# First product of the channel stage: seven half-length products per two unit blocks (one level of Strassen) in place of eight

**Profile.** One profiled execution on the slowest core, in us unless ns is written; L12 is line 12 of the kernel. 1 busy time (PEld: TensorE's weight loads), 2 busy tenths in 40 slices (PEclk: granted clock), 3 DMA queues, 4 the chain that ended last, 5 costly groups with the idle time before them and its releaser, 6 DMA issues.

```text
span 492.7 us, 7881 instructions
## 1 busy us (share of the span) xinstructions
PE 481.7 (98%) x3022; PEld 417.5 (85%) x3022; DVE 208.7 (42%) x530; ACT 176.8 (36%) x367; POOL 158.7 (32%) x164
## 2 busy tenths in 40 slices
PE   6899999999999999999999999999999999999997
PEld 4678888889888899998888998888888888888885
DVE  6778876876673347653221431131131211311312
ACT  5898776777763332113331331010001001100110
POOL 4554564544342779205023079930000000000000
PEclk8799999999999999999999999999999999999999
DMA  6664334432201433102002024400020000200002
GB/s 217 229 209 134 109 108 121 129 108 90 87 2 49 128 114 101 33 1 80 0 11 76 1 86 128 129 22 0 1 86 1 0 0 1 85 1 0 1 0 85
DMA packets 19624, 34.08 MB, mean 69 GB/s; under 512 B 2304, under 2 KB 5376, under 8 KB 19584
## 3 DMA queue, kind: packets, MB, share of 16 engines
q1 hardware_dynamic: 19440, 33.55, 21.8%
q10 hardware_dynamic: 144, 0.00, 0.0%
HBM read 30.39 MB, written 3.15 MB: 68 GB/s over the span
## 4 chain that ended last, share of the span: by engine, by line
PE 94%; DVE 2%; ACT 1%; DMA 1%; issue 1%; SPq 0%; DVEq 0%; ACTq 0%
PE bank L1016 26%; PE bank L1017 25%; PE bank L1018 25%; PE bank L1091 5%; PE bank L1055 4%; PE bank L1031 3%; PE bank L1032 2%; PE bank L1099 2%; PE bank L1071 1%; PE bank L1256 1%; DMA q_raw<-qT 1%; DVE masked L831 1%; DVE q_st L820 0%; ACT q_st L627 0%; PE bank L1063 0%
## 5 line engine op out<-in xcount | busy, mean ns | idle before, releaser
L1005 DVE SCALAR_TENSOR_TENSOR hch_lo<-bank,hch_hi 128x512 fp32r<-128x512 f32 x36 | 24.9, 692 | 153.8 <-ACT hch_hi L773 153.8
L773 ACT ACTIVATE hch_hi<-bank 128x512 fp32r<-128x512 f32 x36 | 21.5, 598 | 169.0 <-PE bank L1018 169.0
L652 ACT ACTIVATE probs<-masked,small 128x288 f32<-128x288 f32 (+1 forms) x96 | 49.0, 512 | 31.3 <-DVE small L831 29.4
L1018 PE MATMUL bank<-up_hi,wc_lo 128*128 128x512 f32 x144 | 56.0, 389 | 0.0
L1017 PE MATMUL bank<-up_lo,wc_hi 128*128 128x512 f32 x144 | 56.0, 389 | 0.0
L1016 PE MATMUL bank<-hch_hi,wc_hi 128*128 128x512 f32 x144 | 56.0, 389 | 0.0
L1017 PE MATMUL bank<-hch_lo,wc_hi 128*128 128x512 f32 x144 | 56.0, 389 | 0.0
L1016 PE MATMUL bank<-up_hi,wc_hi 128*128 128x512 f32 x144 | 56.0, 389 | 0.0
L1018 PE MATMUL bank<-hch_hi,wc_lo 128*128 128x512 f32 x144 | 56.0, 389 | 0.0
L831 DVE CUSTOM_DVE_ANT_0 masked<-bank,masks 128x288 f32<-128x288 f32 (+1 forms) x96 | 40.7, 426 | 22.3 <-PE bank L1032 19.8
L541 POOL TENSOR_TENSOR k_lo<-k_raw,k_hi 128x512 fp32r<-128x512 f32 x23 | 29.8, 1296 | 61.0 <-ACT k_hi L609 61.0
(11 more groups left out here) (128 smaller groups left out, 1020.8 us busy)
## 6 DMA issues: line engine op xcount, KB each, us to landing
stage<-w_c SPq DMA_DIRECT2D x24, 256.0 KB, 2.6
k_raw<-kT SPq DMA_DIRECT2D x23, 256.0 KB, 3.0
q_raw<-qT SPq DMA_DIRECT2D x23, 256.0 KB, 3.4
v_sl<-vL SPq DMA_DIRECT2D x12, 264.0 KB, 2.9
outT<-out_sb SPq DMA_DIRECT2D x11, 256.0 KB, 2.1
stage<-w_sp SPq DMA_DIRECT2D x12, 192.0 KB, 2.6
stage<-w_in SPq DMA_DIRECT2D x8, 256.0 KB, 4.0
stage<-w_out SPq DMA_DIRECT2D x4, 256.0 KB, 3.3
```

The costliest lines, as they stand in the source:

```text
L652: act.activation(probs[:, n % N_PROB, 0:w], masked[:, n % N_MASKED, 0:w], ACT.Exp, bias=least[:, n % 8:n % 8 + 1], scale=-1.0).then_inc(ex ...
L773: act.activation(hch_hi[:, u[2] % N_HCH, :], bank[:, :], ACT.Relu).then_inc(hi_ready, 1)
L1005: dve.scalar_tensor_tensor(out=hch_lo[:, f % N_HCH, :], in0=bank[:, :], scalar=0.0, in1=hch_hi[:, f % N_HCH, :], op0=ALU.max, op1=ALU.subt ...
L1018: return pe.matmul(out, a_lo, b_hi, start=False, stop=last, skip_group_check=skip)
```

**Starting point.**

- time, median of 3 (lowest to highest): 495.41 us (495.21 to 495.42)
- the profiled execution: time, span: 494.53 us, 492.7 us
- busy over the span: PE, PEld, DVE, ACT, POOL: 98%, 85%, 42%, 36%, 32%
- granted TensorE clock, stretches from 90 us on: 1.00
- 370 to 410 us: PE, DVE, ACT, POOL busy: 40.00, 7.94, 4.51, 0.00 us
- 290 to 370 us: PE, DVE, ACT, POOL busy: 80.00, 16.60, 10.13, 30.46 us
- ACT, one `hch_hi` of 512 columns; idle before all 36: 598 ns; 169.0 us
- DVE, one `hch_lo` of 512 columns; idle before all 36: 692 ns; 153.8 us
- DVE, one `out_sb` sum of 512 columns: 684 ns
- a 256 KB load of `w_c` into `stage`, issue to landing: 2.6 us

**Reference program.**

```python
x = np.ascontiguousarray(attn_out.transpose(0, 2, 1, 3)).reshape(B, S, H * D)
x = _moe_ref(x=x, **moe_kwargs)
...
xt = x.transpose(0, 2, 1)
h = np.maximum(xt @ w_tok1, 0.0) @ w_tok2
u = x + h.transpose(0, 2, 1)
h2 = np.maximum(u @ w_ch1, 0.0) @ w_ch2
return (u + h2).astype(np.float32)
```

**Patch.** Two neighbouring blocks of 128 hidden units, two halves of 512 channels and two halves of 256 tokens form a 2 by 2 block product for each chunk. It is made of seven products instead of eight (the form with shared sums), each of two channel blocks by three matmuls of 256 columns. GpSimd makes the four sums of weights from a second load of `w_c1` for each of the 18 pairs, ScalarE rounds them, GpSimd takes their low parts. VectorE makes the four sums of the input for each chunk. The products are joined by ScalarE (one copy) and VectorE (five sums) before Relu and the split. The high parts of the weights that are prepared in the channel stage move from GpSimd to ScalarE. A chunk's output buffer is doubled. `part1` makes four of the products, `part2` three; `channel_down` is unchanged in its arithmetic.

```diff
-        def channel_up_pieces(c, phase):
+
+        def channel_up_pieces(c, ks, phase, kind):
             cols = slice(512 * c, 512 * c + 512)
-            for k in range(KT):
-                piece(f"wc1_{c}", wc1_hi[:, k:k + 1, cols], wc1_lo[:, k:k + 1, cols], w_c1[:, k:k + 1, cols], phase)
+            for k in ks:
+                piece(f"wc1_{c}", wc1_hi[:, k:k + 1, cols], wc1_lo[:, k:k + 1, cols], w_c1[:, k:k + 1, cols], phase, kind)
 
         def channel_down_pieces(first, last):
             for f in range(first, last):
-                piece(f"wc2_{f}", wc2_hi[:, f:f + 1, :], wc2_lo[:, f:f + 1, :], w_c2[:, f:f + 1, :], PH_P)
-
-        channel_up_pieces(0, PH_Y)
-        channel_up_pieces(1, (ready, index[("p", 0, 1, KT - 1)] + 1))
-        channel_down_pieces(0, 3)
-        channel_up_pieces(2, PH_P)
-        channel_down_pieces(3, NF)
+                piece(f"wc2_{f}", wc2_hi[:, f:f + 1, :], wc2_lo[:, f:f + 1, :], w_c2[:, f:f + 1, :], PH_T, "late")
+
+        def sum_pieces(g):
+            p = g % NP
+            for k in range(2):
+                piece(f"sums{g}", sw_hi[g % 2][:, k], sw_lo[g % 2][:, k], w_c1[:, k:KT:2, 2 * P * p:2 * P * p + 2 * P], None, "sum")
+
+        channel_up_pieces(0, range(KT), PH_Y, "weight")
+        sum_pieces(0)
+        sum_pieces(1)
+        channel_up_pieces(1, range(KT), (ready, index[("p", 0, 1, KT - 1)] + 1), "weight")
+        channel_down_pieces(0, 4)
+        channel_up_pieces(2, (0, 1), PH_P, "late")
+        sum_pieces(2)
+        channel_down_pieces(4, 6)
+        sum_pieces(3)
+        channel_up_pieces(2, (2, 3), PH_P, "late")
+        channel_down_pieces(6, 8)
+        sum_pieces(4)
+        channel_down_pieces(8, 10)
+        sum_pieces(5)
+        channel_down_pieces(10, NF)
+        for g in range(6, N_PAIRS):
+            sum_pieces(g)
+        late_n = {n: i for i, n in enumerate(n for n, kind in enumerate(kinds) if kind == "late")}
+        weight_n = {n: i for i, n in enumerate(n for n, kind in enumerate(kinds) if kind == "weight")}
+        sum_at = {n: divmod(i, 2) for i, n in enumerate(n for n, kind in enumerate(kinds) if kind == "sum")}
...
+            def low_late(n):
+                hi, lo, _, _ = pieces[n]
+                pool.wait_ge(late_hi_ready, late_n[n] + 1)
+                pool.tensor_tensor(lo, staged(n), hi, ALU.subtract).then_inc(w_lo_ready, 1)
+
+            def sum_weights(n, g, k):
+                raw, out, i = staged(n), sw_raw[g % 2], 2 * g + k
+                a11, a21, a12, a22 = raw[:, 0, 0:P], raw[:, 0, P:2 * P], raw[:, 1, 0:P], raw[:, 1, P:2 * P]
+                pool.wait_ge(s_stage[n % 3], 16 * (n // 3 + 1))
+                if g >= 2:
+                    pool.wait_ge(part2_done, g - 1)
+                pool.tensor_tensor(out[:, k, 0, :], a21, a22, ALU.add).then_inc(sw_step, 1)
+                pool.tensor_tensor(out[:, k, 2, :], a11, a21, ALU.subtract).then_inc(sw_summed, 1)
+                pool.wait_ge(sw_step, 2 * i + 1)
+                pool.tensor_tensor(out[:, k, 1, :], out[:, k, 0, :], a11, ALU.subtract).then_inc(sw_step, 1)
+                pool.wait_ge(sw_step, 2 * i + 2)
+                pool.tensor_tensor(out[:, k, 3, :], a12, out[:, k, 1, :], ALU.subtract).then_inc(w_lo_ready, 1)
+
+            def low_sums(n, g, k):
+                hi, lo, _, _ = pieces[n]
+                pool.wait_ge(sw_high, 2 * g + k + 1)
+                pool.tensor_tensor(lo, sw_raw[g % 2][:, k], hi, ALU.subtract).then_inc(sw_ready, 1)
...
-                split_weight(n)
+                if kinds[n] == "weight":
+                    split_weight(n)
+                if kinds[n] == "late":
+                    low_late(n)
+                if kinds[n] == "sum":
+                    g, k = sum_at[n]
+                    sum_weights(n, g, k)
+                    if k:
+                        low_sums(n - 1, g, 0)
+                        low_sums(n, g, 1)
...
+            def late_high(n):
+                hi, _, _, phase = pieces[n]
+                act.wait_ge(s_stage[n % 3], 16 * (n // 3 + 1))
+                act.wait_ge(*phase)
+                act.activation(hi, staged(n), ACT.Copy).then_inc(late_hi_ready, 1)
+
+            def sums_high(n):
+                g, k = sum_at[n]
+                act.wait_ge(sw_summed, 2 * g + k + 1)
+                act.wait_ge(w_lo_ready, n + 1)
+                act.activation(sw_hi[g % 2][:, k], sw_raw[g % 2][:, k], ACT.Copy).then_inc(sw_high, 1)
+
+            def weights_until(name):
+                while waiting and waiting[0] < need[name]:
+                    n = waiting.pop(0)
+                    late_high(n) if kinds[n] == "late" else sums_high(n)
+
+            def input_sums_high(c, which):
+                act.wait_ge(t_summed, 4 * c + which.stop)
+                act.activation(t_hi[:, which], t_raw[:, which], ACT.Copy).then_inc(t_high, 1)
+
+            def copy_m1(g):
+                act.wait_ge(m14_done, g + 1)
+                act.activation(st[g % 2][:, 1, :], banks[2 * (g % 2)][:, 0:HC], ACT.Copy).then_inc(m1_copied, 1)
+
+            def hidden_high(g):
+                act.wait_ge(m2_done, g + 1)
+                act.activation(hch_hi[:, g % 2, 0:HC], banks[2 * (g % 2)][:, 0:HC], ACT.Relu).then_inc(h_high, 1)
+                act.wait_ge(whole_ready, 2 * (g + 1))
+                act.activation(hch_hi[:, g % 2, HC:4 * HC], st[g % 2][:, :, :], ACT.Relu).then_inc(h_high, 1)
...
-                if u[0] == "h":
-                    act.activation(hch_hi[:, u[2] % N_HCH, :], bank[:, :], ACT.Relu).then_inc(hi_ready, 1)
+                if u == ("p", 0, 0, 2):
+                    weights_until("sums0")
+                if u == ("p", 0, 1, 2):
+                    weights_until("sums1")
+                if u == ("p", 1, 1, 0):
+                    input_sums_high(0, slice(0, 3))
+                    input_sums_high(0, slice(3, 4))
+
+            copy_m1(0)
+            weights_until("wc2_0")
+            copy_m1(1)
+            weights_until("wc2_1")
+            hidden_high(0)
+            weights_until("wc2_2")
+            hidden_high(1)
+            weights_until("sums2")
+            for g in range(2, N_PAIRS):
+                c, p = divmod(g, NP)
+                copy_m1(g)
+                if g + 1 < N_PAIRS:
+                    weights_until(f"sums{g + 1}")
+                if p == NP - 1 and c + 1 < N_CHUNK:
+                    input_sums_high(c + 1, slice(0, 3))
+                hidden_high(g)
+                if p == NP - 1 and c + 1 < N_CHUNK:
+                    input_sums_high(c + 1, slice(3, 4))
+            assert not waiting
...
+            def input_again(c, ds):
                 cols = slice(CHUNK * c, CHUNK * c + CHUNK)
-                for d in range(KT):
-                    if c:
-                        dve.wait_ge(s_out[d], 16 * c)
-                    dve.tensor_tensor(out_sb[:, d, :], up_hi[:, d, cols].bitcast(F32), up_lo[:, d, cols].bitcast(F32),
+                for d in ds:
+                    if c >= 2:
+                        dve.wait_ge(s_out[d], 16 * (c - 1))
+                    last = index[("p", *divmod(c + 1, 2), d)]
+                    dve.wait_ge(free[last % NW], last // NW + 1)
+                    dve.tensor_tensor(out_sb[c % 2][:, d, :], up_hi[:, d, cols].bitcast(F32), up_lo[:, d, cols].bitcast(F32),
                                       ALU.add).then_inc(up_again, 1)
+
+            def input_sums(c):
+                u = out_sb[c % 2]
+                b11, b12, b21, b22 = u[:, 0:2, 0:HC], u[:, 0:2, HC:CHUNK], u[:, 2:4, 0:HC], u[:, 2:4, HC:CHUNK]
+                dve.wait_ge(up_again, KT * (c + 1))
+                dve.tensor_tensor(t_raw[:, 0], b12, b11, ALU.subtract).then_inc(t_summed, 1)
+                dve.wait_ge(t_summed, 4 * c + 1)
+                dve.tensor_tensor(t_raw[:, 1], b22, t_raw[:, 0], ALU.subtract).then_inc(t_summed, 1)
+                dve.wait_ge(t_summed, 4 * c + 2)
+                dve.tensor_tensor(t_raw[:, 2], b21, t_raw[:, 1], ALU.subtract).then_inc(t_summed, 1)
+
+            def last_input_sum(c):
+                u = out_sb[c % 2]
+                dve.tensor_tensor(t_raw[:, 3], u[:, 2:4, HC:CHUNK], u[:, 0:2, HC:CHUNK], ALU.subtract).then_inc(t_summed, 1)
+
+            def input_sums_low(c, which):
+                dve.wait_ge(t_high, 2 * c + 1 + which.start // 3)
+                dve.tensor_tensor(t_lo[:, which], t_raw[:, which], t_hi[:, which], ALU.subtract).then_inc(t_ready, 1)
+
+            def mid_sums(g):
+                m14, m56 = banks[2 * (g % 2)], banks[2 * (g % 2) + 1]
+                to = st[g % 2]
+                dve.wait_ge(m1_copied, g + 1)
+                dve.wait_ge(part1_done, g + 1)
+                dve.tensor_tensor(to[:, 0, :], m56[:, HC:CHUNK], to[:, 1, :], ALU.add)
+                dve.tensor_tensor(to[:, 2, :], m56[:, 0:HC], to[:, 1, :], ALU.add)
+                dve.tensor_tensor(to[:, 1, :], m14[:, HC:CHUNK], to[:, 1, :], ALU.add).then_inc(mid_ready, 1)
+
```

(231 more changed lines are left out.)

**Estimate beforehand.** TensorE was taken to bound the channel stage: 495.4 - 6 (matmuls) + 7 (pair 2) + 5 (pairs 3 to 6) + 2.5 (entry) + 4 (boundaries) + 1 (last pair) = 509, lowered to 507 us for overlapping waits; range 498 to 514.

**Effect.** Run time went up by 5.2%.

| | before | after |
|---|---|---|
| time, median (lowest to highest) | 495.31 us (494.84 to 495.42) | 520.95 us (519.75 to 521.38) |
| ratio, 95% interval | | 1.0516 (1.05 to 1.0532) |
| span of the profiled execution | 492.7 us | 519.6 us |

A forecast was written before the change was run, and what follows sets the result against it.

The forecast's parts named there:

- The direction: Whole kernel: the change makes it slower, chance 0.85, against 0.12 for faster and 0.03 for the same.
- The matmuls: Channel stage: 756 matmuls of 256 columns (92 us) replace 432 of 512 (97.9 us), gaining about 6 us.
- The weight load: Channel stage on TensorE: a weight load, 0.19 us long, should still hide with matmuls of 256 columns.
- Pair 2's weight sums: First chunk: sums start near 19 us into the stage, ready near 25, wanted near 18; 7 us lost.
- Pairs 3 to 6: First chunk: they lose 1 to 3 us each, as late pieces start only behind `copy_m1`; 5 us.
- The estimate of 0.5 us for a sum of 128 columns: GpSimd's weight sums: about 0.5 us each, from low parts taking 1.29 us for 512 columns and 0.80 for 256.
- The entry: Start of the channel stage: input sums and the first hidden block, with nothing to hide behind, cost 2.5 us.
- The boundaries: The two chunk boundaries: the joins of the products there cost 4 us.
- The last pair: Last pair of hidden blocks: it costs 1 us.

**Why the prediction was wrong.**

The direction was right and the size was not: 507 us was forecast (498 to 514), 520.95 us was measured. The change costs 25.6 us, not 12.

**The main cause.** The sums of weights that the seven products need are made on GpSimd and rounded on ScalarE, in the first chunk in the same queues as the weights that are prepared late, and TensorE waits for them: 11.5 us ahead of two pairs, and most of 3.6 us more at the first chunk boundary. With the sums of weights alone left out (plain blocks in their place, same matmuls) the kernel took 499.32 us, 21.6 us less. With the sums of the input alone left out it took 510.49 us, 10.5 us less. With both left out it took 492.50 us, 2.9 us less than the kernel before (495.37 us in the same comparison). So the arithmetic of the change is a small gain, and what feeds it is the loss. The two effects overlap by 3.6 us (21.6 + 10.5 against 28.5). That fits the first chunk boundary, where both sums stand in ScalarE's queue: a wait of 3.57 us and 2.3 us of half clock became 0.31 us without the weight sums and 1.52 us without the input sums, both times with no half clock behind it, so most of that price goes with either.

**The matmuls: right.** The prediction estimated 0.122 us for 256 columns from the distances at 512 and 384 columns; 0.120 us was measured, and a gain of 7.2 us against 6. The part that a matmul brings of its own, put at some 15 ns, is some 13 ns. The weight load did stay hidden.

**Pair 2's weight sums: right.** Pair 2 is the third pair of hidden blocks of the first chunk. For the wait ahead of it the prediction followed the queue: late high parts behind the second `hidden_high`, low parts, a reused staging slot, then the sums. It named 7 us; the wait was 7.35 us. (From the start of the stage at 299.24 us the sums started at 19.5 us and were ready at 25.7; the prediction had 19 and 25.) With ScalarE's order alone changed, so that those high parts are made earlier, that wait was gone and the kernel took 512.19 us, 8.8 us less.

**Pairs 3 to 6: right together, wrong apart.** 5 us in four waits was forecast; there was one of 4.1 us, ahead of pair 4, the pair with four late pieces in front of it instead of two. The trace shows these four one after the other on GpSimd from 340.31 to 346.3 us, then the sums; no run tests this wait by itself. The estimate of 0.5 us for a sum of 128 columns was good where VectorE does not interfere (0.45 us); over all of them from 270 us on the mean was 0.57 us.

**Left out: the clock. This step failed.** The prediction priced every wait at its own length. But behind the five longest waits TensorE ran at half clock for a while, and the prediction had no term for that: 8.1 us in all. Behind the wait of 7.35 us, some twenty matmuls started 0.213 us apart in place of 0.120 (granted clock 0.50 in that window). With the two longest waits filled by matmuls that nobody reads, the clock stayed at 1.00 behind them, though the same loads and the same work of GpSimd and VectorE remained; so it was TensorE's standing still that lowered it there, and not that other work. The page "TensorE: Matmul & The Clock Gate" of the Trainium skill, section "What's actually happening", says that "the default state is throttled, and activity releases the throttle"; the filled kernel agrees. Filling brought only 2.0 us of the 3.7, though, because GpSimd was still late: pairs 3 and 5 now waited 0.9 and 0.8 us, so the time lost to the clock had partly covered later waits. Not every such price is therefore a gain to be had.

**The entry: mis-sized. This step failed too.** 2.5 us was forecast for the input sums at the entry and the first hidden block. Measured: waits of 2.3 us (in the last `p` units, before the stage) and 2.1 us (at its first matmul), 0.9 us for the first hidden block, together 5.3 us, and 2.1 us of half clock (counted above) behind the first two: 7.4 us. The prediction gives no working for its 2.5 us. The kernel before took 0.68 us for a sum of 512 columns on VectorE; here VectorE and GpSimd both ran longer than before while they worked side by side (timeline of the kernel after):

```profile
291.15 1.06 POOL L606 TENSOR_SCALAR wc_hi<-stage 128x512 fp32r<-128x512 f32 x1
291.76 0.98 DVE L1118 TENSOR_TENSOR t_raw<-out_sb,t_raw 128x512 f32<-128x512 f32 x1
292.29 1.58 POOL L608 TENSOR_TENSOR wc_lo<-stage,wc_hi 128x512 fp32r<-128x512 f32 x1
292.78 1.64 DVE L1120 TENSOR_TENSOR t_raw<-out_sb,t_raw 128x512 f32<-128x512 f32 x1
...
294.34 0.55 DVE L1184 TENSOR_TENSOR up_lo<-bank,up_hi 128x384 fp32r<-128x384 f32 x1
...
294.81 0.67 DVE L1124 TENSOR_TENSOR t_raw<-out_sb 128x512 f32<-128x512 f32 x1
...
294.94 0.55 PE L1509 MATMUL bank<-ident,y_f 128*128 128x128 f32 x3 [2.28 <-DVE up_lo L1184]
...
294.97 1.65 POOL L608 TENSOR_TENSOR wc_lo<-stage,wc_hi 128x512 fp32r<-128x512 f32 x1
...
297.34 1.75 DVE L1128 TENSOR_TENSOR t_lo<-t_raw,t_hi 128x1536 fp32r<-128x1536 f32 x1
...
299.24 0.55 PE L1222 MATMUL bank<-up_hi,wc_hi 128*128 128x256 f32 x1 [2.07 <-DVE t_lo L1128]
```

The same kind of sum of two SBUF tiles took 0.98 and 1.64 us beside GpSimd's work; another took 0.67 us, and GpSimd's difference, which began during it, took 1.65 us. GpSimd's copy took 1.06 us there against 0.62 us before, its difference 1.58 against 1.29. The evacuation `up_lo`, which PE waits for at 294.94 us, stands behind these sums in VectorE's queue. No run took the interference away alone, so its share of the 4.4 us of waits is not settled. The page "SBUF — State Buffer" of the Trainium skill, section "Who interferes with whom", states that a VectorE instruction with two SBUF inputs contends with a GpSimd instruction that reads SBUF. These rows agree: GpSimd's work beside the sums of two SBUF tiles took longer, and so did two of these three sums, while `up_lo`, which has one input in PSUM, kept its 0.55 us (0.56 us before) with GpSimd's copy running beside it.

**The boundaries: near, for another reason.** 4 us was forecast for the joins at the two chunk boundaries; 4.9 us of waits were measured, 3.57 of them ahead of the last hidden block of the first chunk, and 2.3 us of half clock behind that one. That the number came out near is luck: the joins by themselves cost little (0.31 us at that place with the weight sums left out, and the same with both kinds of sums left out), and the rest was ScalarE's queue (weight sums, then input sums, then the hidden block). The last pair cost 0.3 us, not 1.

**The sum.** It came to 509 and was lowered to 507 because small waits might overlap; with the clock's 8.1 us and the entry's further 2.8 us of waits it would have been 520. The other terms were off by 1.6 us too much in all, and TensorE's restarts (some 1.5 to 2 us) had no term; these two cancel by chance.

**What to carry to other kernels.**

Before saving an eighth of the matmul columns, price what feeds the saving: here 7.2 us of TensorE time were bought with 144 sums and 36 low parts on GpSimd, and the queue order alone was worth 8.8 us. Follow each engine's queue in order, past what gates it (a staging slot, a copy of this pair), not its busy share: GpSimd was busy for only 53% of the span. When a wait of some microseconds opens in front of TensorE, look at the granted clock behind it as well; here it cost 8.1 us beside 22.0 us of waits.

**What the runs showed of the hardware beyond what was expected.**

- In the kernel after, the granted clock was at its half level behind each wait of 2.1 to 7.4 us, at a price of 0.6 to 2.3 us each, and behind the wait ahead of pair 4 it fell only at 353.65 us, 1.15 us after TensorE had started again. The length of the wait did not settle it: with the two longest waits filled, the first wait at the entry was 2.28 us as before, and the clock behind it stayed at 1.00 (0.6 us lost behind it in the kernel after). Behind the wait of 1.52 us at the boundary without the input sums it stayed at 1.00 too, and so it did behind all shorter waits.
- At full clock 256 columns started 0.120 us apart, which is 256 columns at 2.4 GHz (0.107 us) and some 13 ns more; at half clock they started 0.213 us apart, which is 256 columns at 1.2 GHz with nothing more.
- VectorE's sum of two SBUF tiles of 512 columns took 0.67 to 1.64 us at the entry, where GpSimd worked beside it; GpSimd's own sums of 128 columns took 0.45 us alone, 0.9 us beside such sums (369.69 to 371.43 us) and up to 1.97 us beside a difference of 1536 columns (446.20 us).
